# Moving the second feed-forward layer's weight tiles in SBUF, and a last step that finishes its outputs unit by unit

### What is the reference?

```python
# attention: B=4, H=8, S=768, D=48; a decayed linear attention with a state per head
for t in range(S):
    y[:, :, t] = r_t @ (state + (u * k_t) v_t^T)
    state = w * state + k_t v_t^T
x = y as 3072 tokens x 384
h = maximum(x @ w_in, 0)                 # 384 -> 2048
x2 = (h * h) @ w_out                     # 2048 -> 384   (first layer)
out = ((x2 @ w_a) * (x2 @ w_b)) @ w_out2 # 384 -> 1536 -> 384   (second layer)
```

### What was edited?

- Second layer's tile: now a and b high (768 columns), a and b low (768), then a gap of 116 columns, w_out high (384) and w_out low (384); TILE2 = 2432 columns, 9728 bytes, 19 times 512. So a and b begin on a multiple of 512 bytes, and both w_out parts 464 bytes past one (6608 = 12 x 512 + 464).
- `rkv` and `late_weights` are declared before `y_pad`, so `late_weights` begins on a multiple of 512 as well; what stands behind it moves by 23040 bytes, 45 times 512.
- A tile is split by two instructions on ACT and two on DVE (768 and 384 columns) instead of one each.
- As the tiles are longer, room for tiles 2 to 11 comes free after 2, 4, 5, 7, 8, 10, 12, 13, 15, 16 steps of the last block's first layer (before: 2, 3, 5, 6, 8, 9, 11, 12, 14, 15). The last tile is split beside step 0 of the second layer.
- The last step runs, unit by unit, two matmuls with g_hi and one with g_lo. ACT copies units 0 and 2, DVE units 1 and 3. SP stores units 0, 1 and 2, ACT's queue stores unit 3.

```diff
+    AB2, OUT2, TILE2 = 2 * DM, 4 * DM + 116, 6 * DM + P
+    LATE_SIZE = -(-2 * RKV // P) * P
...
+        with nc.sbuf_tensor("rkv", [P, 2, RKV], F32) as rkv:
+            pass
+        late_weights = sb("late_weights", [P, LATE_SIZE], F32R)
         y_pad = sb("y_pad", [P, PAIRS, 2 * P])
...
-        with nc.sbuf_tensor("rkv", [P, 2, RKV], F32) as rkv:
-            pass
-        late_weights = sb("late_weights", [P, LATE * 2 * W2], F32R)
...
             if i < N1 + LATE:
-                return late_weights, (i - N1) * 2 * W2, W2
-            return weights, (i - N1 - LATE) * 2 * W2, W2
+                return late_weights, (i - N1) * TILE2
+            return weights, (i - N1 - LATE) * TILE2
+
+        def weight_parts(i):
+            to, at = weight_tile(i)
+            part = lambda o, n: to[:, at + o:at + o + n]
+            slot = stage[:, i % STAGES, :]
+            if i < N1:
+                return [(slot[:, 0:W1], part(0, W1), part(W1, W1))]
+            return [(slot[:, 0:AB2], part(0, AB2), part(AB2, AB2)),
+                    (slot[:, AB2:W2], part(OUT2, DM), part(OUT2 + DM, DM))]
...
-            return 0 if i < N1 + LATE else -(-(i - N1 - LATE + 1) * W2 // W1)
+            return 0 if i < N1 + LATE else -(-(i - N1 - LATE + 1) * TILE2 // (2 * W1))
...
+            for source, hi, _ in weight_parts(i):
+                last = nc.scalar.activation(hi, source, ACT.Copy)
+            last.then_inc(w_hi_made, 1)
...
+            for source, hi, lo in weight_parts(i):
+                last = eng.tensor_tensor(lo, source, hi.bitcast(F32), ALU.subtract)
+            last.then_inc(w_lo_made, 1)
...
-            for e in range(UNITS):
-                sp.wait_ge(acc_read, BLOCKS * KT + LAST * UNITS + e + 1)
-                for i in range(2):
-                    sp.dma_start(out_t[2 * i + e % 2, LAST, :, e // 2, :], y_out[i * T:(i + 1) * T, e, :])\
-                        .then_inc(y_stored, 16)
+            sp.wait_ge(even_out, 1)
+            store_unit(sp, 0)
+            sp.wait_ge(odd_out, 1)
+            store_unit(sp, 1)
+            sp.wait_ge(even_out, 2)
+            store_unit(sp, 2)
...
+                if n == LAST and j == N2 - 1:
+                    for b in range(UNITS):
+                        times_hi(b)
+                        if b == 0:
+                            pe.wait_ge(g_lo_done, STEPS1 + n * N2 + j + 1)
+                        times_lo(b).then_inc(chunk_done, 1)
+                    return
...
+                if n == LAST:
+                    for b in (0, 2):
+                        act.wait_ge(chunk_done, b + 1)
+                        nc.scalar.activation(y_out[:, b, :], acc2[b][:, 0:DM], ACT.Copy).then_inc(even_out, 1)
+                    act.wait_ge(odd_out, 2)
+                    store_unit(act, 3)
+                    return
...
+            dve.wait_ge(y_stored, LAST * 4 * 16)
+            for b in (1, 3):
+                dve.wait_ge(chunk_done, b + 1)
+                nc.vector.tensor_copy(y_out[:, b, :], acc2[b][:, 0:DM]).then_inc(odd_out, 1)
```

More of the change, by code:

```diff
@@ L55, in attention_ffn_kernel @@
     assert B == 4 and BT == 512 and H * D == DM and KT == PAIRS - 1
-    assert 2 * RKV >= LATE * 2 * W2 and (N2 - LATE) * 2 * W2 <= N1 * 2 * W1
+    LATE_SIZE = -(-2 * RKV // P) * P
+    assert LATE_SIZE >= LATE * TILE2 and (N2 - LATE) * TILE2 <= N1 * 2 * W1
     TURN, LATER, SCORE, MIX, SPLIT = range(5)
@@ L217, in attention_ffn_kernel @@
         up2_done, chunk_done, y_stored = sem("up2_done"), sem("chunk_done"), sem("y_stored")
+        even_out, odd_out = sem("even_out"), sem("odd_out")
         def after(eng, signal, count):
@@ L239, in weight_tile @@
             if i < N1:
-                return weights, i * 2 * W1, W1
+                return weights, i * 2 * W1
             if i < N1 + LATE:
-                return late_weights, (i - N1) * 2 * W2, W2
-            return weights, (i - N1 - LATE) * 2 * W2, W2
+                return late_weights, (i - N1) * TILE2
[8 more added lines that the diff above has]
+                    (slot[:, AB2:W2], part(OUT2, DM), part(OUT2 + DM, DM))]
         def room_for(i):
-            return 0 if i < N1 + LATE else -(-(i - N1 - LATE + 1) * W2 // W1)
+            return 0 if i < N1 + LATE else -(-(i - N1 - LATE + 1) * TILE2 // (2 * W1))
         def stage_count(i):
@@ L309, in split_beside, with split_beside2 @@
             return []
+        def split_beside2(j):
+            return [i for i in range(N1 + LATE, N1 + N2) if j == 0 and room_for(i) == N1]
         def split_hi(eng, i):
-            to, at, n = weight_tile(i)
             eng.wait_ge(stage_loaded[i % STAGES], stage_count(i))
@@ L317, in split_hi, with store_unit @@
                 eng.wait_ge(down_done, N1 * LAST + room_for(i))
-            nc.scalar.activation(to[:, at:at + n], stage[:, i % STAGES, 0:n], ACT.Copy)\
-                .then_inc(w_hi_made, 1)
+            for source, hi, _ in weight_parts(i):
+                last = nc.scalar.activation(hi, source, ACT.Copy)
+            last.then_inc(w_hi_made, 1)
         def split_lo(eng, i):
-            to, at, n = weight_tile(i)
             eng.wait_ge(w_hi_made, i + 1)
-            eng.tensor_tensor(to[:, at + n:at + 2 * n], stage[:, i % STAGES, 0:n],
-                              to[:, at:at + n].bitcast(F32), ALU.subtract)\
-                .then_inc(w_lo_made, 1)
+            for source, hi, lo in weight_parts(i):
+                last = eng.tensor_tensor(lo, source, hi.bitcast(F32), ALU.subtract)
+            last.then_inc(w_lo_made, 1)
+        def store_unit(eng, e):
+            for i in range(2):
+                eng.dma_start(out_t[2 * i + e % 2, LAST, :, e // 2, :], y_out[i * T:(i + 1) * T, e, :])\
+                    .then_inc(y_stored, 16)
         block = ctx.enter_context(nc.Block())
@@ L609, in up @@
                 q = n % 2
-                to, at, w_n = weight_tile(f)
+                to, at = weight_tile(f)
                 for kt in range(KT):
                     hi = to[:, at + kt * P:at + (kt + 1) * P]
-                    lo = to[:, at + w_n + kt * P:at + w_n + (kt + 1) * P]
+                    lo = to[:, at + W1 + kt * P:at + W1 + (kt + 1) * P]
                     nc.tensor.matmul(hid[f % 2][:, :], hi, xT[:, q, HI, kt, :], start=(kt == 0), stop=False)
@@ L620, in down @@
             def down(n, f):
-                to, at, w_n = weight_tile(f)
+                to, at = weight_tile(f)
                 hi = lambda m: to[:, at + DM + m * P:at + DM + (m + 1) * P]
-                lo = lambda m: to[:, at + w_n + DM + m * P:at + w_n + DM + (m + 1) * P]
+                lo = lambda m: to[:, at + W1 + DM + m * P:at + W1 + DM + (m + 1) * P]
                 pe.wait_ge(g_hi_done, n * N1 + f + 1)
@@ L735, in up2 @@
                 q = n % 2
-                to, at, w_n = weight_tile(N1 + j)
+                to, at = weight_tile(N1 + j)
                 for i in range(2):
@@ L742, in up2 @@
                         o = at + i * DM + kt * P
-                        hi, lo = to[:, o:o + P], to[:, o + w_n:o + w_n + P]
+                        hi, lo = to[:, o:o + P], to[:, o + AB2:o + AB2 + P]
                         nc.tensor.matmul(dst, hi, xT[:, q, HI, kt, :], start=(kt == 0), stop=False)
@@ L750, in down2, with times_hi, times_lo @@
             def down2(n, j):
-                to, at, w_n = weight_tile(N1 + j)
-                hi = to[:, at + 2 * DM:at + W2]
-                lo = to[:, at + w_n + 2 * DM:at + w_n + W2]
+                to, at = weight_tile(N1 + j)
+                hi = to[:, at + OUT2:at + OUT2 + DM]
+                lo = to[:, at + OUT2 + DM:at + OUT2 + 2 * DM]
                 pe.wait_ge(g_hi_done, STEPS1 + n * N2 + j + 1)
+                def times_hi(b):
+                    p_hi = g_hi[:, j % 2, b * P:(b + 1) * P]
+                    nc.tensor.matmul(acc2[b][:, 0:DM], p_hi, hi, start=(j == 0), stop=False)
+                    nc.tensor.matmul(acc2[b][:, 0:DM], p_hi, lo, start=False, stop=False)
+                def times_lo(b):
+                    return nc.tensor.matmul(acc2[b][:, 0:DM], g_lo[:, j % 2, b * P:(b + 1) * P], hi,
+                                            start=False, stop=(j == N2 - 1))
+                if n == LAST and j == N2 - 1:
[5 more added lines that the diff above has]
+                    return
                 for b in range(UNITS):
@@ L757, in down2 @@
                         pe.wait_ge(acc_read, BLOCKS * KT + ((n - 1) * UNITS + b + 1 if n > 0 else 0))
-                    p_hi = g_hi[:, j % 2, b * P:(b + 1) * P]
-                    nc.tensor.matmul(acc2[b][:, 0:DM], p_hi, hi, start=(j == 0), stop=False)
-                    nc.tensor.matmul(acc2[b][:, 0:DM], p_hi, lo, start=False, stop=False)
+                    times_hi(b)
                 pe.wait_ge(g_lo_done, STEPS1 + n * N2 + j + 1)
                 for b in range(UNITS):
[L763 to L766, removed]
+                    last = times_lo(b)
                 last.then_inc(down_done, 1)
```

(15 more changed lines are left out.)

### Where does the old version spend its time?

One profiled execution on the slowest core, in us unless ns is written; L12 is line 12 of the kernel. 1 busy time (PEld: TensorE's weight loads), 2 busy tenths in 40 slices (PEclk: granted clock), 3 DMA queues, 4 the chain that ended last, 5 costly groups with the idle time before them and its releaser, 6 DMA issues.

```text
span 944.6 us, 16434 instructions
## 1 busy us (share of the span) xinstructions
PE 927.8 (98%) x7079; PEld 790.5 (84%) x7079; DVE 384.3 (41%) x552; ACT 289.2 (31%) x491; POOL 127.8 (14%) x124
## 2 busy tenths in 40 slices
PE   8999999999999999999999999999999999999997
PEld 6877888888888888888888888888888888888886
DVE  7787745544554544335552322222222222222221
ACT  3434333333233333335551222212222222222212
POOL 6355332223222231000000000000000000000000
PEclk9999999999999999999999999999999999999999
DMA  9937344304124031004330002002002002001001
GB/s 164 167 92 135 69 128 50 68 35 68 31 72 68 1 68 52 1 18 151 92 118 1 1 1 67 1 1 67 1 1 67 1 1 67 1 1 33 1 1 34
DMA packets 106167, 47.08 MB, mean 50 GB/s; under 512 B 78317, under 2 KB 104558, under 8 KB 106094
## 3 DMA queue, kind: packets, MB, share of 16 engines
q1 hardware_dynamic: 99360, 41.30, 20.0%
q10 hardware_dynamic: 6734, 4.72, 2.2%
HBM read 32.25 MB, written 9.44 MB: 44 GB/s over the span
## 4 chain that ended last, share of the span: by engine, by line
PE 93%; SPq 2%; DVE 2%; issue 1%; ACT 1%; DMA 0%; ACTq 0%; DVEq 0%
PE banks L745 11%; PE banks L746 11%; PE banks L744 10%; PE banks L630 7%; PE banks L631 7%; PE banks L634 7%; PE banks L614 7%; PE banks L616 6%; PE banks L615 6%; PE banks L760 5%; PE banks L759 5%; PE banks L763 5%; PE banks L493 2%; PE banks L539 1%; PE banks L552 1%; PE banks L523 1%
## 5 line engine op out<-in xcount | busy, mean ns | idle before, releaser
L1122 DVE TENSOR_TENSOR g_raw<-banks,g_raw 128x512 f32<-128x512 f32 x72 | 49.8, 692 | 284.6 <-PE banks L746 284.6
L745 PE MATMUL banks<-xT,weights 128*128 128x512 f32 x360 | 141.1, 392 | 0.0
L746 PE MATMUL banks<-xT,weights 128*128 128x512 f32 x360 | 141.0, 392 | 0.0
L744 PE MATMUL banks<-xT,weights 128*128 128x512 f32 x360 | 140.2, 389 | 0.0
L1031 DVE TENSOR_TENSOR g_lo<-g_raw,g_hi 128x512 fp32r<-128x512 f32 x96 | 72.5, 755 | 116.9 <-ACT g_hi L790 116.8
L630 PE MATMUL banks<-g_hi,weights 128*128 128x512 f32 x288 | 116.2, 404 | 0.0
L614 PE MATMUL banks<-xT,weights 128*128 128x512 f32 x288 | 112.8, 392 | 0.7 <-DVE xT L1036 0.3
L631 PE MATMUL banks<-g_hi,weights 128*128 128x512 f32 x288 | 112.3, 390 | 0.0
L616 PE MATMUL banks<-xT,weights 128*128 128x512 f32 x288 | 112.2, 389 | 0.0
L615 PE MATMUL banks<-xT,weights 128*128 128x512 f32 x288 | 112.1, 389 | 0.0
L790 ACT ACTIVATE g_hi<-g_raw 128x512 fp32r<-128x512 f32 x96 | 60.7, 633 | 157.5 <-PE banks L634 132.0
(11 more groups left out here) (116 smaller groups left out, 1254.4 us busy)
## 6 DMA issues: line engine op xcount, KB each, us to landing
rkv<-in_v SPq DMA_DIRECT2D x24, 192.0 KB, 5.0
x_dram<-x SPq DMA_DIRECT2D x6, 768.0 KB, 3.6
xT<-x_dram SPq DMA_DIRECT2D x6, 768.0 KB, 4.9
result<-x SPq DMA_DIRECT2D x20, 192.0 KB, 3.0
xT<-y_pad SPq DMA_DIRECT2D x22, 144.0 KB, 2.8
stage<-in_moe_w_out SPq DMA_DIRECT2D x16, 192.0 KB, 3.1
rkv<-in_k SPq DMA_DIRECT2D x12, 192.0 KB, 4.0
rkv<-in_k SPq DMA_DIRECT2D x24, 96.0 KB, 3.9
```

Of the source, the lines that this page charges most:

```text
L744: nc.tensor.matmul(dst, hi, xT[:, q, HI, kt, :], start=(kt == 0), stop=False)
L745: nc.tensor.matmul(dst, hi, xT[:, q, LO, kt, :], start=False, stop=False)
L746: last = nc.tensor.matmul(dst, lo, xT[:, q, HI, kt, :], start=False, stop=(kt == KT - 1))
```

### How fast was the old version?

| | |
|---|---|
| time, median of 3 runs | 947.22 us (946.08 to 947.53) |
| the profiled execution's own time | 946.35 us |
| its span | 944.6 us |
| mean granted clock of TensorE | 0.998 of full |
| busy: PE, PEld, DVE, ACT, POOL | 98%, 84%, 41%, 31%, 14% |
| second layer in the trace | from 487.97 us (its first up2) to the end |

### What happened to the run time?

New time over old: 0.9938, so faster.

| | before | changed |
|---|---|---|
| median (runs) | 946.65 us (4) | 940.69 us (4) |
| ratio to before, 95% interval | | 0.9938 [0.9924, 0.9953] |
| the profiled execution, its span | 946.35, 944.6 us | 940.80, 939.1 us |

The prediction was 5.7 us (941.5 us), with a range of 938.5 to 945.0.

The account below looks back on a forecast made before the run. The prediction took PE, busy 98% of the span, to bound the kernel. Its terms -1.1 - 2.5 - 2.1 = -5.7 us took 946.35 to 940.65, the median 947.2 to 941.5 us, range 938.5 to 945.0.

Parts of the forecast that it names:

- a and b of the late tiles: Second layer, twelve steps with tiles in late_weights: on multiples of 512 they go from 6.32 to 6.23 us, -1.1 us.
- w_out: Second layer's 72 steps: w_out 464 bytes past a multiple brings between -5.0 and +0.6 us; half the possible gain taken, -2.5.
- the best pace: Shortest second-layer step, summed from the best stretches of up2 and down2: 2.04 + 2.04 + 1.39 + 0.69 = 6.16 us.
- its +0.6 us: Most that w_out's offset could cost, read at the late down2 (352 bytes): 0.01 us in each of 60 steps.
- The last step: Tail: unit-by-unit order and two store queues make SP's last store start 2.2 us earlier; taken as -2.1 us.
- the wait for g_lo: Last step: PE waits about 0.12 us before the third matmul, with an estimated signal's way from DVE to PE.
- The landing: Tail: with two queues feeding the DMA engines, the last store lands 2.2 to 3.0 us after its issue.
- The splits and the later room: First layer's last block: twelve more ACT and DVE instructions and later loads cost nothing, hidden behind PE's 4.08 us per step.
- 1 (full rhythm): Second layer: the offset mends both width switches, every step 6.16 us, 8.3 saved with the tail, 938.9 us; chance 0.30.
- 2 (as at 352): Second layer: w_out's offset costs 0.01 us a step or does nothing, total -2.6, 944.6 us (944.0 if nothing); chance 0.22.
- 3 (place doesn't matter): Second layer: late steps are slow for another reason, so only the tail is won, 945.1 us; chance 0.07.
- 4 (a shifted w_out leaves up2 out of rhythm for all 18 matmuls): Second layer: 60 ordinary up2 each lose 0.09 us, +5.4, and late steps win nothing, 950.5 us; chance 0.06.

Follow-up runs that it names:

- Experiment 2: The kernel before with only late_weights moved to a multiple of 512 bytes: 944.43 us for 945.97, ratio 0.9986.
- experiment 3: The changed kernel with w_out back on a multiple of 512 bytes: 942.38 us for 945.97 of the kernel before, ratio 0.9967.
- experiment 4: The kernel before with late_weights on a multiple of 512 bytes and every down2 matmul made 512 columns wide: 985.92 us in one execution.
- experiment 1: The kernel before with only the last step changed, layout and splits as before: 943.99 us for 945.97, ratio 0.9978.
- experiment 7: The changed kernel with w_out's high part 480 bytes past a multiple of 512, its low part on a multiple: 940.65 us in one execution.
- experiment 6: The changed kernel with w_out 480 bytes past a multiple of 512, timed over rounds: 938.00 us for 945.85 of the kernel before, ratio 0.9913.

### Why the prediction came out

**a and b of the late tiles, -1.1 us: right.** Experiment 2 has 1.2 by its steps and 0.9986 by its time. Step and size were read from the earlier trace rows and held. One reading was loose: up2 of step 1 stands ahead of down2 of step 0, so the step from 566.40 to 572.72 has a late up2 and the first eight of a late down2. The slow g_lo matmuls of the late down2 are what makes 6.24 of 6.23 in the next two, and the sum stays as it was.

**w_out, -2.5 us: right sign, size too large, and in part luck.** It measured -1.9 (experiment 3). This was the term that no row decided; I had taken half of what lay between nothing and the best pace. The same working would have given -2.5 for any offset that no row shows, and those tried give from -4.3 (480) to +2.4 (496) against offset 0; that 464 came near the half was luck. What happened in its place: the change of offset saved all that up2 lost (2.08 to 2.04 for its first nine), not half, and in down2 it replaced slips in the first eight by a slightly slow pace in all twelve, +0.01 us. The reading that the loss belongs to the switch of widths, on which the best pace stood, was shown by experiment 4. (The last two down2 that I compared are not at the same addresses, as I wrote, but at places equal modulo 512; experiment 4 has the same addresses.) The best pace, 6.16 a step, was real: 480 reaches 6.17. The late down2 foretold 352 well, 6.24, but its +0.6 us was no bound for what an offset can cost: 496 takes 6.26, 72 x 0.033 = 2.4 us more than a multiple of 512.

**The last step, -2.1 us: right.** 2.0 to 2.1 by experiment 1 (1.98 by medians, 0.0022 x 946 = 2.1), 2.2 in the trace. Inside it one figure was off: the wait for g_lo, put at 0.12 us with a signal's way that no row gave, cost about 0.04. The third matmul starts 0.35 after the first of the step (932.28 for 931.93), as if there were no wait, and only the one behind it comes 0.04 late (0.22 for 0.18). The landing grew from 2.2 to 2.3 or 2.4, as taken, not to 3.0: the second queue did little harm.

**The splits and the later room, nothing: right.** The first layer's last block in the changed kernel has the same step as the earlier trace rows, 4.08 us:

```profile
442.25 0.68 PE banks L659 x3
446.33 0.68 PE banks L659 x3
```

and its fullest window has DVE busy 2.82 of 4.10 us, less than the 3.12 of the earlier trace rows, as the splits fall on other steps than before:

```profile
463.10:467.20 4.10, 4.10 (x20) 3.40 (x19) 2.82 (x6) 2.78 (x5) 0.00 (x0) 1.00 0.48 144
```

**The sum.** -1.2 - 1.9 - 2.2 = -5.3, of 5.55 between the profiled executions. Of what is left, 0.16 lies ahead of the second layer, which starts that much earlier. That is within scatter: in the profiled executions of the kernels that differ from the changed one in w_out's offset alone, that start varies by 1.5 us. My 5.7 came near the 5.55 because 0.6 too much in w_out stood against 0.1 too little in each of the other two terms and this scatter.

**The rivals.** 1 (full rhythm) did not come at 464, but exists at 480 and 224. 2 (as at 352) is what 352 does, not 464. 3 (place doesn't matter) fell by experiments 2 and 3; the rule of the Trainium skill that I weighed ("TensorE: Matmul & The Clock Gate", Part 2, Step-by-step: loading weights takes nothing from the running matmul) does not cover this case, since here equal matmuls take between 6.17 and 6.26 us a step by the place of one operand alone. 4 (a shifted w_out leaves up2 out of rhythm for all 18 matmuls) came at no offset tried: up2 takes 4.12 us at most. The one offset that loses clearly, 496, loses in down2.

**Open.** Why these offsets. No run shifted g_hi, g_lo or xT, and eight offsets of the many were tried. That two operand streams, the moving one and the next weights, meet in SBUF is an argument, not a result. All offsets are counted from the beginning of `weights`; that it begins on a multiple of 512 is assumed, and no run shows it. If it doesn't, all the offsets named here are off by one and the same amount, and the steps measured at them stand.

### What carries over to other kernels?

When PE is busy all the time, compare start to start of equal matmuls in different places of the program: here nine took 2.04, 2.08 or 2.10 us, and this showed what was to be won before anything was changed. Where matmuls of two widths alternate, the place of the moving operand can be worth half a percent of the kernel (6.23 to 6.17 us a step); sweep it in steps of 16 bytes and read the step length from one profile, as good and bad neighbours lie 16 bytes apart. Here a row at one offset (352) did not tell what another would do. In a tail of many small stores count the issues of the queue, and give the last ones to a queue that is idle.

### What did the runs show of the hardware that was not expected?

- In steady stretches at full clock a matmul of 512 columns starts 0.227 us after the one ahead (2.04 / 9), one of 384 columns 0.173 (1.39 / 8). The 128 columns between them cost 0.054 us, 0.42 ns each, which is one period of the upper clock level, 2.4 GHz; on top of its columns counted so (0.2133 and 0.160 us) each matmul takes 0.013 to 0.014 us.
- w_out offsets 224 and 480 give the same step and the same three parts of it, 0 and 256 too.
- Between 480 and 496 bytes the step goes from 6.17 to 6.26 us: 7 us in 940 for 16 bytes.
- The same nine matmuls at the same addresses take 2.08 us behind matmuls of 384 columns and 2.04 behind matmuls of 512 (experiments 2 and 4), and 2.06 or 2.04 with the place of an operand that only the matmuls ahead read (experiments 7 and 6): their pace depends on the matmuls ahead.
